# Another staging and another order of steps in the opening of a fused mixing and mixture-of-experts kernel

**Profile.** How to read it: one execution, slowest core, us unless ns; L and a number is a source line. 1 busy time by engine, 2 the same in 40 slices (tenths; PEclk the granted TensorE clock), 3 DMA queues, 4 the chain that set the end, 5 groups by cost and what they waited for, 6 DMA issues and landing times.

```text
span 1338.1 us, 35681 instructions
## 1 busy us (share of the span) xinstructions
PE 1159.4 (87%) x12139; PEld 1040.7 (78%) x12139; DVE 884.8 (66%) x1732; ACT 657.0 (49%) x1120; POOL 723.4 (54%) x506
## 2 busy tenths in 40 slices
PE   4464419899999999999999999989999987999996
PEld 2222118889898999888898989989998976999996
DVE  5776817869697886869687786959787532333332
ACT  5446314454545546464555547464645532444442
POOL 3347532747566474746556574846656462333333
PEclk9786759999999999999999999999999998999998
DMA  7654652442535344442534344443533325333322
GB/s 255 194 169 150 200 164 44 98 88 50 117 66 129 54 98 85 101 92 50 129 54 119 64 101 82 98 85 57 127 52 84 56 57 118 50 47 50 48 25 25
DMA packets 110751, 124.79 MB, mean 93 GB/s; under 512 B 11372, under 2 KB 102788, under 8 KB 108928
## 3 DMA queue, kind: packets, MB, share of 16 engines
q0 software_dynamic: 45024, 46.59, 22.0%
q1 hardware_dynamic: 65568, 75.92, 19.8%
HBM read 62.82 MB, written 60.22 MB: 92 GB/s over the span
## 4 chain that ended last, share of the span: by engine, by line
PE 64%; POOL 11%; DVE 9%; issue 6%; DMA 6%; ACT 3%; SPq 1%; another core or an unknown queue 0%; DVEq 0%; ACTq 0%; POOLq 0%
PE psum L1106 9%; PE psum L1108 9%; PE psum L1109 9%; PE psum L1093 6%; PE psum L1089 6%; POOL sorted_rows L390 6%; PE psum L1090 6%; PE psum L1091 6%; PE psum L1092 6%; POOL out_rows L401 4%; DMA st<-sorted_rows 2%; PE psum L1078 2%; DVE prod L657 2%; DVE w2s L684 2%; PE psum L1034 1%
## 5 line engine op out<-in xcount | busy, mean ns | idle before, releaser
L401 POOL DMA_INDIRECT out_rows<-late,st x238 | 389.9, 1638 | 461.4 <-ACT late L532 329.9
L886 DVE SCALAR_TENSOR_TENSOR hidden<-psum,hidden 128x512 f16<-128x512 f32 x476 | 327.1, 688 | 364.4 <-ACT hidden L521 340.0
L521 ACT ACTIVATE hidden<-psum 128x512 f16<-128x512 f32 x476 | 282.0, 596 | 458.2 <-PE psum L1093 411.2
L1106 PE MATMUL psum<-w2s,hidden 128*128 x1904 | 469.1, 246 | 26.8 <-ACT late L532 26.1
L1109 PE MATMUL psum<-w2s,hidden 128*128 x1904 | 468.9, 246 | 0.9 <-issue 0.9
L1108 PE MATMUL psum<-w2s,hidden 128*128 x1904 | 469.1, 246 | 0.4 <-issue 0.4
L1089 PE MATMUL psum<-xT,w1s 128*128 128x256 f16 x952 | 260.4, 274 | 3.9 <-ACT xT L517 3.2
L1090 PE MATMUL psum<-xT,w1s 128*128 128x256 f16 x952 | 260.3, 273 | 0.0
L1091 PE MATMUL psum<-xT,w1s 128*128 128x256 f16 x952 | 260.2, 273 | 0.0
L1092 PE MATMUL psum<-xT,w1s 128*128 128x256 f16 x952 | 260.1, 273 | 0.0
L1093 PE MATMUL psum<-xT,w1s 128*128 128x256 f16 x952 | 260.1, 273 | 0.0
(11 more groups left out here) (171 smaller groups left out, 1280.9 us busy)
## 6 DMA issues: line engine op xcount, KB each, us to landing
st<-sorted_rows SPq DMA_DIRECT2D x119, 202.0 KB, 3.5
xb<-in_x SPq DMA_DIRECT2D x12, 1344.0 KB
out_rows<-zeros SPq DMA_DIRECT2D x19, 576.0 KB
st<-in_moe_w SPq DMA_DIRECT2D x8, 768.0 KB, 8.2
out_rows<-late,st POOLq DMA_INDIRECT x238
wb<-in_weight_gen SPq DMA_DIRECT2D x14, 224.0 KB
st<-in_moe_w SPq DMA_DIRECT2D x4, 512.0 KB
st<-in_moe_w SPq DMA_DIRECT2D x8, 256.0 KB
```

Of the source, the lines that this page charges most:

```text
L401: pool.indirect_dma_start(out=out, out_offset=bass.IndirectOffsetOnAxis(ap=xr[t % XB][:, s, D + E:D + E + 1].bitcast(I32), axis=0), in_=yo ...
L521: act.activation(hh[:, 2 * q:2 * q + 2, :].rearrange("p j t -> p (j t)"), psH[q][:, :], ACT.Relu).then_inc(hh_ready, 1)
L886: v.scalar_tensor_tensor(hl[:, hq, :].rearrange("p j t -> p (j t)"), psH[q][:, :], 0.0, hh[:, hq, :].rearrange("p j t -> p (j t)"), ALU.ma ...
L1106: nc.tensor.matmul(o, hh[:, j, hs], hi, start=(j == 0 and s == 0), stop=False, skip_group_check=True)
```

**Old kernel.**

- median of 3 runs (lowest to highest): 1323.07 us (1319.68 to 1327.34)
- the profiled execution: 1340.02 us, its span 1338.1 us
- busy over the span: TensorE, VectorE, GpSimd, ScalarE: 1159.4, 884.8, 723.4, 657.0 us
- tile 0 reaches TensorE: 202.25 us
- TensorE's granted clock, 0 to 160 us and 204 to 1338 us: 0.79 and 0.99 of full speed

**Task.**

```python
# first layer: K = 7 taps, 8 heads, softmax over the taps
w = exp(weight_gen - max(weight_gen)); w = w / (sum(w) + 1e-9)
y[s] = sum over k of w[s, :, k] * x[s + k - 6]          # rows before the sequence are zero
# second layer: E = 8 experts, D = 192, F = 1024
logits = y @ w_gate + log1p(exp(y @ w_noise)) * noise    # [14336, 8]
top2, gates = the two largest logits and their softmax
out[row] += gates[row, k] * (relu(y[row] @ w1[e]) @ w2[e])   # e = top2[row, k]
```

**Change tried.** Nothing changes in what is computed, nor from the tile loop on. In the front:

- **Raw weights.** The float32 weights of experts 2, 3 and 4 are staged in the places in `w1s` and `w2s` that belong to experts 5, 6 and 7, which are not written until later. Experts 0, 5 and 7 use the first staging buffers, experts 1 and 6 the second. So the loads of experts 0 to 4 wait for nothing; those of 5, 6 and 7 wait for the low halves of experts 0, 1 and 5. ScalarE's squares for experts 5 to 7 wait until the raw weights in their places have been used.
- **Low halves.** VectorE makes all eight low halves of w1. GpSimd's two instructions for each of experts 0 to 5 are gone.
- **SP's queue.** The loads of experts 1 to 4 come early; the nineteen zero pieces go out in one block after expert 6, and ahead of the taps' weights of chunk 3 and of expert 7.
- **Orders.** ScalarE, VectorE and TensorE have new lists of calls. `normalise_w` is cut in two steps so that its first, which doesn't need x's scale, can go ahead of `scale_x`; `weight_sums(e)` waits for the scales of expert e - 1; the squares run up to two experts ahead of the scales; products of the third chunk that stood ahead of the second chunk's positions now stand behind them, as do the low halves of expert 6.

```diff
+        spare = {2: 5, 3: 6, 4: 7}
+        raw1 = [w1_slot[spare[e]] if e in spare else st1[int(e in (1, 6))][:, :, :] for e in range(E)]
+        raw2 = [w2_slot[spare[e]] if e in spare else st2[int(e in (1, 6))][:, :, :] for e in range(E)]
...
             def load_expert(e):
-                if e >= 2:
-                    sp.wait_ge(st_free[buf], e // 2)
+                if e >= 5:
+                    sp.wait_ge(w1_low, {5: 1, 6: 2, 7: 6}[e])
...
+            load_expert(1)
             load_w(1)
             load_x(1)
-            load_expert(1)
+            load_expert(2)
             sp.dma_start(noise_sb[:, :, :], noise_p).then_inc(noise_loaded, 16)
-            sp.wait_ge(zeros_set, 1)
-            zero_out(range(0, 2))
-            load_expert(2)
+            load_expert(3)
+            load_expert(4)
             sp.wait_ge(taps_done, 1)
             load_x(2)
-            load_expert(3)
             load_w(2)
-            zero_out(range(2, 4))
-            load_expert(4)
-            zero_out(range(4, 6))
             load_expert(5)
-            zero_out(range(6, 8))
-            load_w(3)
             load_expert(6)
-            zero_out(range(8, 10))
+            sp.wait_ge(zeros_set, 1)
+            zero_out(range(0, pieces))
+            load_w(ALONE)
             load_expert(7)
-            zero_out(range(10, pieces))
             sp.wait_ge(taps_done, ALONE)
             load_x(ALONE)
             make_halo()
...
-            for e in range(5):
-                low_w1(e)
             scatter_all(0)
-            low_w1(5)
             sent(0)
             scatter_all(1)
```

More of the change, by code:

```diff
@@ L327, in write_pads @@
                 sp.wait_ge(pads_written, 16 * (E + 1))
-            for free in st_free:
-                sp.wait_ge(free, E // 2)
-            sp.wait_ge(st2_free, E)
+            sp.wait_ge(w1_low, E)
+            sp.wait_ge(w2_low, E)
             for t in range(TILES):
@@ L888, in low_hidden @@
                                        ).then_inc(hl_ready, 1)
+            taps_of, routing = [products_alone(n) for n in range(ALONE)], [route(n) for n in range(ALONE - 1)]
+            norms = [normalise_w(n) for n in range(ALONE)]
             emit(shift_w(0))
+            next(norms[0])
             emit(scale_x(0))
[L892 to L895, removed]
+            emit(norms[0])
+            next(taps_of[0])
@@ L896, in _ @@
+            next(taps_of[0])
             weight_scales(0)
-            next(made)
-            next(made)
+            next(taps_of[0])
+            low_w1(0)
+            next(taps_of[0])
+            next(taps_of[0])
+            weight_scales(1)
             low_w2(0)
-            next(made)
+            next(taps_of[0])
+            low_w1(1)
+            next(taps_of[0])
             emit(shift_w(1))
-            next(made)
-            weight_scales(1)
-            next(made)
+            weight_scales(2)
@@ L905, in _ @@
+            low_w2(1)
             dve.wait_ge(consts, CONSTS)
+            emit(low_rows(0))
+            next(norms[1])
             emit(scale_x(1))
[L908 to L914, removed]
+            emit(norms[1])
+            next(taps_of[1])
+            next(taps_of[1])
+            low_w1(2)
             low_w2(2)
-            next(routing)
@@ L917, in _ @@
-            next(made)
             weight_scales(3)
-            next(routing)
-            next(made)
+            next(taps_of[1])
+            next(routing[0])
+            low_w1(3)
+            next(taps_of[1])
+            next(routing[0])
+            weight_scales(4)
+            next(taps_of[1])
             dve.wait_ge(noise_loaded, 16)
-            next(routing)
+            next(routing[0])
+            next(routing[0])
+            next(routing[0])
+            next(taps_of[1])
             low_w2(3)
-            next(made)
@@ L925, in _ @@
[L925 to L928, removed]
+            next(routing[0])
+            emit(routing[0])
+            next(taps_of[1])
             emit(shift_w(2))
-            next(made)
-            emit(routing)
-            weight_scales(4)
+            weight_scales(5)
+            low_w1(4)
+            emit(low_rows(1))
+            next(norms[2])
             emit(scale_x(2))
-            emit(normalise_w(2))
+            emit(norms[2])
@@ L936, in _ @@
+            next(taps_of[2])
+            next(taps_of[2])
             low_w2(4)
[L937 to L941, removed]
+            next(routing[1])
+            low_w1(5)
+            next(routing[1])
             low_w2(5)
-            next(routing)
-            next(made)
             weight_scales(6)
-            next(routing)
-            next(made)
-            next(routing)
+            next(routing[1])
@@ L949, in _ @@
+            next(routing[1])
+            next(routing[1])
+            next(taps_of[2])
+            next(routing[1])
+            emit(routing[1])
+            next(taps_of[2])
             low_w1(6)
             low_w2(6)
[L951 to L957, removed]
+            next(taps_of[2])
+            emit(lay_out(2, 0, TPC))
+            next(taps_of[2])
@@ L1136, in _ @@
-            weight_sums(2)
-            add_products(1, range(0, 2))
+            transpose_group(0, 0, 2)
+            transpose_group(0, 1, 2)
             weight_sums(3)
-            add_products(1, range(2, 5))
+            logits(0, 0, 2)
+            transpose_group(0, 2, 2)
+            logits(0, 1, 2)
+            transpose_group(0, 3, 2)
+            logits(0, 2, 2)
+            logits(0, 3, 2)
+            add_product(1, 0)
+            add_product(1, 1)
+            add_product(1, 2)
@@ L1153, in _ @@
+            transpose_group(2, 0, 2)
+            transpose_group(2, 1, 2)
+            logits(2, 0, 2)
+            transpose_group(2, 2, 2)
+            logits(2, 1, 2)
+            transpose_group(2, 3, 2)
+            logits(2, 2, 2)
+            logits(2, 3, 2)
             pe.wait_ge(table_ready, 3)
             transpose_x(0)
-            for free in st_free:
-                pe.wait_ge(free, E // 2)
-            pe.wait_ge(st2_free, E)
+            pe.wait_ge(w1_low, E)
+            pe.wait_ge(w2_low, E)
```

183 lines of the change are left out of this document (102 added, 81 removed).

**Predicted.** No engine was full; the front, ending at tile 0's arrival, was bound by VectorE up to R, then the halo. R 112 plus 45.7 put tile 0 at 157.7 instead of 202.25, so 1323.1 - 44.6 = 1278.5 us, range 1263 to 1299.

**After the run.** The edit saved 3.7% of the run time.

| | median (lowest to highest) | tile 0 on TensorE | R, chunk 1's positions written |
|---|---|---|---|
| before | 1325.2 us (1319.7 to 1328.7) | 202.3 | 159.4 |
| after | 1275.8 us (1270.1 to 1277.4) | 154.5 | 108.1 |

The ratio is 0.963, 95% interval 0.959 to 0.968: faster by 49.4 us, where 44.6 were forecast. The last two columns are from the two profiled executions. In those the front is shorter by 202.25 - 154.47 = 47.8 us.

What follows compares the result with a forecast made beforehand.

Steps and rivals of the forecast that it cites:

- VectorE's stalls: Before R, VectorE operations stretched by GpSimd's twelve tensor operations return to their undisturbed times, saving 30.9 us.
- VectorE's work before R: VectorE's busy time up to R falls from 116.0 to 88.0 us after stalls, added low halves and moved work.
- The waits that are left: VectorE's remaining waits before R, for a load, exp, squares, sums and low rows, total 15.0 us.
- TensorE's clock: TensorE's products up to R run partly at the low clock, so R is 112 us instead of 108.
- the fifth wait: VectorE's wait at `low_rows(0)`, with sums 2 held until 34 us for the squares: 3.1 us.
- After R: From R to tile 0, chunk 2's remaining work, then x, the halo and tile 0's load take 45.7 us.
- The halo reading: Ahead of tile 0's load, the halo copy runs on one DMA engine for 22.3 us and holds that load.
- DMA: In SP's queue, zeros go out from 55 to 91 us; expert 7 lands at 105, before its scales at 122.
- The low clock: Rival: TensorE stays at its low clock before R, giving R 121 and 1287.5 us; chance 0.15.
- the halo doesn't hold tile 0: Rival: the scatters, not the halo, decide when tile 0 arrives, at 146, giving 1267 us; chance 0.10.
- The scatters are locked out: Rival: VectorE's low halves delay each of 16 scatters by 1.3 us, tile 0 at 163, 1284 us; chance 0.08.
- Expert 7: Rival: in SP's queue expert 7's load comes late behind the zeros, slower than before, up to 1351 us; chance 0.03.

Runs made afterwards that it cites:

- e4: The kernel before with only VectorE making all low halves of w1, orders, staging and SP's queue kept: 1294.5 us.
- e5: The changed kernel with GpSimd again making the low halves of w1 of experts 0 to 5: 1303.0 us.
- e7: The changed kernel with the zero pieces spread over SP's queue and two staging buffers again, without the spare places: 1299.3 us.
- e8: The kernel before with the new staging and SP queue, the compute engines' orders and GpSimd's low halves kept: 1312.2 us.
- e1: The changed kernel with the halo copies cut into column pieces so that sixteen DMA engines carry them: 1264.4 us.
- e2: The changed kernel with the same one-engine halo copies issued behind the first eight tile loads: 1262.7 us.
- e3: The kernel before with the halo copies over sixteen DMA engines, nothing else: 1312.1 us.

**Why the prediction was right.**

**VectorE's stalls, 30.9 us: right.** L682 takes 1.82 and L676 2.35 us in all instances. e4 gives the net of stalls and added work as 19.3 us of R where the terms made 16.8. What the terms didn't say is that the price of a GpSimd operation depends on what VectorE runs beside it: 30.9 us in the old orders, about 35 in the new ones (e5).

**VectorE's work before R, 88.0 us: right.** 86.8, in 162 instructions.

**The waits that are left, 15.0 us: right, and place by place.** Foreseen 3.5, 0.6, 2.9, 3.2, 3.1 and 1.7; the rows have 3.3, 0.6, 3.6, 3.2, 4.4 and 1.4: 16.5. (The group of L845 above shows 4.9 for 4.4 because it goes beyond R.) The other 4.7 us of VectorE's idle time up to R are mostly its small gaps, which were put at 5. `weight_scales(0)` came at 18.4 (18.0 foreseen), the mixing of chunk 0 ended at 41.2 (40). e7 shows that the squares don't keep two steps ahead without the spare places. The prediction's account of the old waits is half right: it named the staging buffers first, but with them out of the way e8's R stays, so in the old kernel it was not the buffers. Its 22.0 us for the sums of squares also holds 1.9 behind R; up to R there are 20.1, and 6.1 that the profile puts down to no engine.

**TensorE's clock, 4 us: the term that was mis-sized.** R was 108.1, the chain's 108 and not the 112 I took. The granted clock was 0.85 up to R against 0.79. The last two products of chunk 0 took 7.1 us where the chain had 5.7, which makes the 1.3 us more in the fifth wait; the other stretches with a low clock, like the 8.15 us for two products from 73.1 (0.65 granted), lay beside VectorE's work but for the 1.4 us of the sixth.

**After R, 45.7 us: right.** Chunk 2's products were done at 123.9, R + 15.8 (16.4 foreseen). Tile 0 came at R + 46.4. The halo reading is shown by e1, e2 and e3, and that it now decides over the scatters by e1: without it R + 31.3. The scatters took 24.5 us, with stalls of 2.79, 1.42, 2.73 and 1.43 us against 0.96, so 4.5 of the 5 us allowed:

```profile
110.90 2.79 POOL L388 DMA_INDIRECT sorted_rows<-late,pos  x1 [0.30 <-issue]
```

Here the prediction said too little. It gave the halo's move behind R as a gain of 3 us that is handed back, by comparison with a kernel in which the halo was late too. e4 shows what an early halo is worth: with the old order of products it is issued at R, and tile 0's load takes 3.7 us. The change puts four products, and so the halo, behind R, and 11 to 13 us of its possible gain stay there, which e1 and e2 fetch. No run keeps the four products ahead of R in the changed kernel; they would put R 7.0 us later, so only part of it would be won that way.

**DMA: right, with little in hand.** The zeros were issued from 53.9 to 95.7 (55 to 91 foreseen), expert 7's weights from 98.2. They arrived some 4 us later than foreseen; the DMA engines were still full (share 0.94 to 1.05 from 100 to 109 us), with zeros by the order of the queue. ScalarE waited 5.0 us for them and read them at 109.1, its squares were ready by 113, the scales were wanted at 121.5.

```profile
109.06 1.91 ACT L444 ACTIVATE w1s<-st 128x2048 bf16<-128x2048 f32 x1 [5.00 <-DMA st<-in_moe_w]
```

**The sum.** Front 47.8 us instead of 44.6: 3.9 from R, less 0.7 behind it.

**The rivals.** The low clock didn't come (R 108, not 121). That the halo doesn't hold tile 0 is refuted by e1 to e3. The scatters are locked out four times, not sixteen, and covered by the halo. Expert 7 was covered by 8 us. Nor were transfers the bound: the engines moved 301 GB/s up to R, where some 270 were wanted, and of VectorE's waits up to R only the first 3.3 us are put down to one.

**What to carry to other kernels.**

Follow the chain past the engine that is busy to the transfer that ends it, and ask which engine of sixteen carries it: a small copy with a row count that doesn't divide can stand before everything issued after it, and moving work on another engine decides when it starts. Tensor operations on GpSimd should be priced by what VectorE runs beside them, small operations too, and not by GpSimd's idle time. Here deeper staging gained nothing until the orders asked for it, and the new orders lost much of their worth without it.

**What the runs showed of the hardware beyond this.**

- A VectorE product of 128x1 elements took 4.04 us beside a GpSimd tensor operation, 0.15 otherwise; products with one operand in PSUM kept their 1.75 us.
- A transfer on one DMA engine (25 to 27 GB/s, share 0.06) lengthened the landing of scatters from 2.4 to 5.5 us and of the tile loads issued while it ran from 2.5 to 15.8 us.
- A scatter issued by GpSimd took 2.1 to 3.0 us and not 0.96 when VectorE's low half of a w1 ran beside it, and the next one 1.4 beside the low half of w2 that followed.
- The scatters of a chunk that were issued behind a block of zeros landed 8.6 to 9.0 us after the last was issued.
